# Fused attention and two feed-forward layers: the steps of a pass in another order, and twelve casts moved from ScalarE to VectorE

**Profile.** The page is one execution under the profiler, slowest core; times in us unless marked ns, Lnnn a source line. Parts: engine busy times, 40 slices in busy tenths (PEclk is TensorE's granted clock), DMA queues, the critical chain, the costliest instruction groups (busy, mean ns, idle before and its releaser), DMA issues.

```text
span 643.1 us, 10850 instructions
## 1 busy us (share of the span) xinstructions
PE 578.4 (90%) x3690; PEld 561.7 (87%) x3690; DVE 454.2 (71%) x663; ACT 360.8 (56%) x788; POOL 88.8 (14%) x105
## 2 busy tenths in 40 slices
PE   0756998979998979998979999699999999999994
PEld 1756988979998979998979999599999999999993
DVE  7767966976757977757977755756767767767662
ACT  1458664737664737655727654635556666656551
POOL 3451601320301320301310300000000000000000
PEclk9877999989999989999989999889999999999997
DMA  8972330523330523330521005500201202002002
GB/s 141 278 109 39 62 61 27 88 50 87 60 65 24 94 41 86 61 61 29 93 37 49 0 12 197 170 21 19 74 1 73 75 1 74 0 1 75 1 0 76
DMA packets 44438, 40.41 MB, mean 63 GB/s; under 512 B 2800, under 2 KB 42096, under 8 KB 44400
## 3 DMA queue, kind: packets, MB, share of 16 engines
q1 hardware_dynamic: 40944, 35.22, 24.8%
q10 hardware_dynamic: 3456, 4.72, 2.1%
HBM read 30.49 MB, written 9.44 MB: 62 GB/s over the span
## 4 chain that ended last, share of the span: by engine, by line
PE 37%; DVE 28%; ACT 14%; issue 10%; DMA 2%; SPq 1%; DVEq 0%; ACTq 0%
PE ps_mm L89 9%; PE ps_mm L91 8%; PE ps_mm L90 8%; DVE cv L800 5%; DVE gate L808 5%; DVE cv L803 4%; ACT cv L563 4%; DVE sqs L767 4%; ACT gate L569 4%; ACT h L555 2%; PE ps_y L940 2%; PE ps_y L941 2%; PE ps_y L942 2%; PE ps_scores L913 2%; DVE sq L762 2%
## 5 line engine op out<-in xcount | busy, mean ns | idle before, releaser
L485 ACT ACTIVATE xT<-ps_y 32x128 f32<-32x128 f32 (+2 forms) x216 | 58.1, 269 | 61.7 <-PE ps_y L942 55.6
L89 PE MATMUL ps_mm<-sqs,wv 128*128 128x384 f32 x192 | 67.8, 353 | 18.0 <-DVE sqs L767 17.4
L89 PE MATMUL ps_mm<-xm_k,wk 128*128 128x384 f32 x192 | 67.2, 350 | 0.0
L767 DVE TENSOR_TENSOR sqs<-sq,sqs 128x384 fp32r<-128x384 f32 x64 | 52.5, 823 | 20.3 <-ACT sqs L511 19.9
L91 PE MATMUL ps_mm<-sqs,wv 128*128 128x384 f32 x192 | 65.7, 342 | 0.0
L90 PE MATMUL ps_mm<-sqs,wv 128*128 128x384 f32 x192 | 65.4, 341 | 0.0
L91 PE MATMUL ps_mm<-xm_k,wk 128*128 128x384 f32 x192 | 64.5, 336 | 0.0
L90 PE MATMUL ps_mm<-xm_k,wk 128*128 128x384 f32 x192 | 64.4, 336 | 0.0
L434 POOL TENSOR_TENSOR qd<-raw,qd 112x512 f32<-112x512 f32 x24 | 28.7, 1197 | 255.4 <-DVE qd L714 255.4
L569 ACT ACTIVATE gate<-cv 128x768 f32<-128x768 f32 x32 | 27.1, 847 | 61.6 <-DVE cv L803 56.3
L89 PEld LDWEIGHTS ps_mm<-sqs,wv 128*128 128x128 f32 x192 | 36.5, 190 | 22.9 <-DVE sqs L767 22.8
(11 more groups left out here) (135 smaller groups left out, 1656.2 us busy)
## 6 DMA issues: line engine op xcount, KB each, us to landing
raw<-in_qka SPq DMA_DIRECT2D x48, 288.0 KB, 5.5
vraw<-in_v SPq DMA_DIRECT2D x24, 192.0 KB, 2.4
x_scratch<-rs ACTq DMA_DIRECT2D x24, 192.0 KB, 1.9
x<-x_scratch SPq DMA_DIRECT2D x12, 384.0 KB, 4.4
out_y<-ys SPq DMA_DIRECT2D x24, 192.0 KB, 2.1
sq_landing<-in_w_k SPq DMA_DIRECT2D x3, 512.0 KB, 9.4
stage<-in_w_in SPq DMA_DIRECT2D x3, 512.0 KB, 5.1
stage<-in_w_out SPq DMA_DIRECT2D x8, 192.0 KB, 3.2
```

Of the source, the lines that this page charges most:

```text
L89: nc.tensor.matmul(out_ap, w_hi, x_hi, start=first, stop=False)
L485: last = nc.scalar.activation(xT[q0:q0 + rows, g, 1 + c * CH:1 + (c + 1) * CH], ps_y[r0:r0 + rows, p * CH:(p + 1) * CH], ACT.Copy)
L767: nc.vector.tensor_tensor(sqs[1][:, n % GF, :], sq[n % 2][:, :], sqs[0][:, n % GF, :].bitcast(f32), ALU.subtract).then_inc(sq_lo, 1)
```

**Timings so far.**

| what | before |
|---|---|
| median of three runs | 644.59 us (642.99 to 646.43) |
| profiled execution, its span | 644.79 us, 643.1 us |
| TensorE busy | 578.4 us, 90% of the span |
| VectorE busy | 454.2 us, 71% |
| ScalarE busy | 360.8 us, 56% |
| GpSimd busy | 88.8 us, 14% |
| mean granted TensorE clock | 0.962 of full speed |

**Computes.**

```
state = alpha[t] * state + outer(k[t], v[t]);  y[t] = q[t] @ state        # attention, per head
xk = mu_k * x + (1 - mu_k) * x_prev;  xr = mu_r * x + (1 - mu_r) * x_prev  # layer 2
x2 = sigmoid(xr @ w_r) * (relu(xk @ w_k) ** 2 @ w_v)
h = relu(x2 @ w_in);  out = (h * sigmoid(conv3(h)) @ w_out)                # layer 3
```

**Modification.** The lists FRONT, BACK, START and LAST are written anew, with steps of their own for the scans (D), the last square of a half (Q), and the weights of layer 3 (W, Y, Z). Scans of a chunk stand ahead of the outputs of the one before, with two buffers for `after` and three for `qd`. The high part of a mix is cast on VectorE right behind the mix. High parts of w_in go from VectorE to ScalarE, low parts of w_k from GpSimd to VectorE, and some memsets from VectorE to GpSimd; the first loads wait for less. The core of the diff:

```
-FRONT = [("R", 0), ("A1", 3), ("R", 1), ("R", 2), ("A2", 3), ("K", 0), ("K", 1), ("A1", 4),
-         ("K", 2), ("K", 3), ("A2", 4), ("K", 4), ("K", 5), ("A1", 5), ("K", 6), ("K", 7), ("A2", 5), ("V", 0),
-         ("X", 6), ("X", 7), ("V", 1), ("X", 8), ("X", 9), ("V", 2), ("X", 10), ("X", 11), ("S", 2)]
-BACK = [("R", 3), ("R", 4), ("R", 5), ("K", 8), ("A1", 0), ("K", 9), ("K", 10), ("A2", 0), ("K", 11), ("A1", 1),
-        ("K", 12), ("K", 13), ("A2", 1), ("K", 14), ("A1", 2), ("K", 15), ("V", 3), ("A2", 2), ("X", 0), ("V", 4),
-        ("X", 1), ("X", 2), ("X", 3), ("V", 5), ("X", 4), ("X", 5), ("S", 5)]
+FRONT = [("R", 0), ("A1", 3), ("R", 1), ("R", 2), ("D", 4), ("A2", 3), ("K", 0), ("K", 1), ("A1", 4), ("K", 2),
+         ("D", 5), ("A2", 4), ("K", 3), ("K", 4), ("A1", 5), ("K", 5), ("A2", 5), ("K", 6), ("K", 7), ("Q", 7),
+         ("X", 6), ("X", 7), ("X", 8), ("V", 0), ("X", 9), ("X", 10), ("X", 11), ("V", 1)]
+BACK = [("D", 0), ("V", 2), ("S", 2), ("R", 3), ("R", 4), ("R", 5), ("K", 8), ("K", 9), ("A1", 0), ("K", 10), ("D", 1),
+        ("A2", 0), ("K", 11), ("A1", 1), ("K", 12), ("D", 2), ("A2", 1), ("K", 13), ("A1", 2), ("K", 14), ("D", 3),
+        ("A2", 2), ("K", 15), ("Q", 15), ("X", 0), ("X", 1), ("X", 2), ("V", 3), ("X", 3), ("X", 4), ("X", 5),
+        ("V", 4), ("V", 5), ("S", 5)]
-START = [(kind, c) for c in range(NC // 2) for kind in ("A1", "A2")] + [("X", m) for m in range(6)]
+START = [("D", 0), ("D", 1), ("A1", 0), ("D", 2), ("A2", 0), ("A1", 1), ("D", 3), ("A2", 1), ("A1", 2), ("A2", 2)]
+START += [("X", m) for m in range(6)]
-LAST = [step for step in BACK if step[0] in "RKVS" and step not in (("V", 4), ("V", 5), ("S", 5))]
-LAST += [("H", 0), ("V", 4), ("H", 1), ("V", 5), ("S", 5)]
+LAST = [step for step in BACK if step[0] in "RKVSQ" and step not in (("V", 4), ("V", 5), ("S", 5))]
+LAST[LAST.index(("K", 11)):LAST.index(("K", 11))] = [("W", 0)]
+LAST[LAST.index(("K", 12)):LAST.index(("K", 12))] = [("W", 1)]
+LAST[LAST.index(("K", 13)):LAST.index(("K", 13))] = [("W", 2)]
+LAST[LAST.index(("V", 3)):LAST.index(("V", 3))] = [("Y", 0)]
+LAST += [("V", 4), ("Z", 0), ("H", 0), ("V", 5), ("S", 5), ("H", 1)]
...
                     hold(sp, kd_done, b, NC, c - 2)
                     hold(sp, vpad_done, b, NC, c - 2)
-                    for a in range(2):
+                    for a in (1, 0):
+                        if isinstance(b, int) and c < 3 and a == 0:
+                            sp.wait_ge(gaps, c + 1)
+                            sp.wait_ge(raw0_zeros, 1)
                         sp.dma_start(raw[i][64 * a:64 * a + D, :, :, 0:CH], qka[b, c, a]).then_inc(raw_in[i], 16)
...
+                    nc.gpsimd.memset(raw[0][32:64, 0:3:2, :, 0:CH], 0.0).then_inc(raw0_zeros, 1)
...
-                def mix_high(b, m):
-                    half, r, g = m // 6, m // GD % 2, m % GD
-                    hold(act, mix_done, b, NX, NX + m + 1)
-                    hold(act, tile_done, b, NT, users(m))
...
-                    nc.scalar.activation(xm[r][0][:, g, half * TW:(half + 1) * TW], mix[m % NMIX][:, :],
-                                         ACT.Copy).then_inc(mix_hi, 1)
...
+                def wi_high(g):
+                    if g == 0:
+                        act.wait_ge(wi_in, 16 * GD)
+                        act.wait_ge(tile_done, NT * B + PLACE["R", 5] + 1)
+                    nc.scalar.activation(wi[0][:, g, :], stage2[:, g * FF:(g + 1) * FF], ACT.Copy).then_inc(w2_hi, 1)
...
-                    hold(dve, raw_in[c % 3], b, 64, 32 * (c // 3 + 1))
...
-                    hold(dve, state_done, b, NC - 1, c - 1 if c >= 1 else 0)
+                    hold(dve, raw_in[c % 3], b, 64, 32 * (c // 3 + 1))
+                    hold(dve, state_done, b, NC - 1, max(c - 2, 0))
+                    hold(dve, knat_ps, b, NC - 1, c - 1 if c >= 2 else 0)
...
+                def mix_high(b, m):
+                    half, r, g = m // 6, m // GD % 2, m % GD
+                    hold(dve, mix_done, b, NX, NX + m + 1)
+                    hold(dve, tile_done, b, NT, users(m))
...
+                    nc.vector.tensor_copy(xm[r][0][:, g, half * TW:(half + 1) * TW],
+                                          mix[m % NMIX][:, :]).then_inc(mix_hi, 1)
...
                             mixed(b, n)
-                            if n % 6:
-                                mix_low(b, n - 1)
-                            if n % 6 == 5:
-                                mix_low(b, n)
...
+                            mix_high(b, n)
+                            mix_low(b, n)
```

More of the change, by code:

```diff
@@ L97, in batch @@
     def batch(b, kind, n):
-        half = n // GF if kind == "K" else n // GD
-        return B if b is None else b if half else later(b)
+        half = n // GF if kind in "KQ" else n // GD
+        return B if b is None else b if half or (kind, n) in (("V", 2), ("S", 2)) else later(b)
     def row(t):
@@ L151, in network @@
                 vpad = [sb(f"vpad{i}", [P, NP, 2, PE2]) for i in range(2)]
-                after = sb("after", [ROWS, NP, GAP])
+                after = [sb(f"after{i}", [ROWS, NP, GAP]) for i in range(2)]
                 seeds = sb("seeds", [ROWS, NP, GAP])
                 starts = sb("starts", [ROWS, NP, GAP])
-                qd = [sb(f"qd{i}", [ROWS, NP, GAP]) for i in range(2)]
+                qd = [sb(f"qd{i}", [ROWS, NP, GAP]) for i in range(3)]
                 kd = [sb(f"kd{i}", [ROWS, NP, CH]) for i in range(2)]
@@ L251, in network @@
             w_hi_done = sem("w_hi_done")
-            w_lo_done = sem("w_lo_done")
+            w_lo_done = [sem(f"w_lo_done{i}") for i in range(3)]
             gaps = attention("gaps")
+            raw0_zeros = attention("raw0_zeros")
             excess_done = attention("excess_done")
@@ L266, in network @@
             probs_done = attention("probs_done")
+            probs_zeros = attention("probs_zeros")
             update_done = attention("update_done")
@@ L350, in _ @@
                     for c in range(NC):
-                        if c < 3:
-                            sp.wait_ge(gaps, c + 1)
                         load(0, c)
-                        if c == 1:
+                        if c == 2:
                             sp.dma_start(mus[:, :, :], mu).then_inc(mu_in, 16)
                             weights(wr)
-                        if c == 2:
                             weights(wk)
+                        if c == 3:
                             weights(wv)
@@ L405, in _ @@
             def _(pool):
+                if attends:
+                    nc.gpsimd.memset(raw[0][32:64, 0:3:2, :, 0:CH], 0.0).then_inc(raw0_zeros, 1)
+                    pool.wait_ge(raw0_zeros, 1)
                 nc.gpsimd.memset(xT[:, :, 0:1], 0.0).then_inc(consts, 1)
@@ L415, in _ @@
                     for s in state:
-                        nc.gpsimd.memset(s[:, :, :], 0.0)
+                        last = nc.gpsimd.memset(s[:, :, :], 0.0)
+                    last.then_inc(consts, 1)
                     for t in vpad:
-                        last = nc.gpsimd.memset(t[:, :, :, :], 0.0)
-                    last.then_inc(consts, 1)
+                        nc.gpsimd.memset(t[:, :, :, :], 0.0)
+                    for t in probs:
+                        last = nc.gpsimd.memset(t[:, :, :], 0.0)
+                    last.then_inc(probs_zeros, 1)
                 for s in stored:
@@ L426, in w_low @@
                     nc.gpsimd.tensor_tensor(parts[1][:, g, :], src, parts[0][:, g, :].bitcast(f32),
-                                            ALU.subtract).then_inc(w_lo_done, 1)
+                                            ALU.subtract).then_inc(w_lo_done[GROUP[id(parts)]], 1)
                 def queries(b, c):
-                    i = c % 2
+                    i, qds = c % 2, qd[c % 3]
                     hold(pool, decay_done, b, NC, c + 1)
+                    nc.gpsimd.tensor_tensor(qds[:, :, 1:GAP], raw[c % 3][:, 0, :, 0:CH], qds[:, :, 1:GAP],
+                                            ALU.mult).then_inc(qd_done, 1)
                     hold(pool, v_in[c % 3], b, 32, 16 * (c // 3 + 1))
                     hold(pool, y_done, b, NC, c - 1)
-                    nc.gpsimd.tensor_tensor(qd[i][:, :, 1:GAP], raw[c % 3][:, 0, :, 0:CH], qd[i][:, :, 1:GAP],
-                                            ALU.mult).then_inc(qd_done, 1)
                     wide_ones = ones[:, 0:D].unsqueeze(1).to_broadcast([P, NP, D])
@@ L443, in run @@
                 def run(b, steps):
[L444 to L447, removed]
                     for kind, n in steps:
-                        if att and kind == "A1" and n + 1 < NC:
-                            queries(b, n + 1)
-                        if first:
+                        if attends and kind == "D":
+                            queries(b, n)
+                        if isinstance(b, int):
                             for m in WEIGHT_STEPS.get((kind, n), ()):
-                                w_low(m)
```

(121 more changed lines are left out.)

10 lines of the change are left out of this document (2 added, 8 removed).

**After the run.** Change in run time: -2.9%.

The changed kernel takes 625.65 us (median of four, 624.84 to 626.74) beside 643.9 us for the one before (four runs too); the ratio is 0.9712, with a 95% interval of 0.9678 to 0.9745. The forecast was 626 us. The total came out as forecast; the places where the 18 us lie did not.

The account below looks back on a forecast made before the run. The prediction took TensorE to bound the looped passes nearly everywhere, starving in two places of each. Gains of 13.5 (loop), 3 (tail) and 2 (start) summed to 18.5 us, so 626 us, range 611 to 642.

Parts of the forecast that it names:

- The start: Before the loop, TensorE waits 14.5 us for first queries, 7.3 for first mix; moved memsets and split loads credited 2 us.
- The loop's gain: In the three looped passes, filling TensorE's two starved places and slow clock gives 4.5 us a pass, 13.5 in three.
- the rest of the order would take only a third back: VectorE stays close to full between K8 and K15, so only two thirds of 6.8 us a pass are credited.
- chunk 2's outputs fill the wait: In each looped pass, A2 2, ready TensorE work put ahead of K15 and V3, should fill their wait; no separate size.
- The last stretch: In the tail, ScalarE's w_out casts (2.98 us on the chain) now come behind the last square's high part: 3 us.
- The casts of the mixes: Twelve casts a looped pass leave ScalarE for VectorE, estimated 0.26 us each, 3.1 us a pass, where VectorE has idle time.
- the forecast's way to a slower kernel: VectorE, already full before V3, takes all 48 casts, fillers win nothing: 12.5 us, so 657 us; slower had chance 0.10.

**Why the prediction was right in its total and wrong in its parts.**

The main cause of the 18 us: the last stretch of layer 2, from the first tile R of its last half to layer 3's first use of w_out, went from 50.0 to 39.1 us by its new list of steps. In it the casts of w_in and w_out, and the parts of layer 3's first input, no longer keep VectorE and ScalarE from the squares that TensorE waits for. With that list and the engines of these casts alone put back as before, the stretch took 47.9 us and the kernel 637.99 us instead of 625.65. How much is w_in's and how much that input's was not tried apart. The start gave another 5.3 us, and the three looped passes 2.6 us.

- **The loop's gain was forecast as 13.5 us and was 2.6 us.** The prediction held that TensorE starves for 1.9 us at a pass's start and 3.5 us before the tiles V, with 1.4 us of slow clock behind, and that two thirds of these 6.8 us come back. Both places were filled: the wait before V3 went from 3.5 to 0.3 us, and the one at the start, which was for chunk 0's scans and queries and not for ScalarE's range check, from 2.0 us to 0.8. What failed is the step that the rest of the order would take only a third back. TensorE still waits 5.5 us a pass, as before. The scores of chunks 1 and 2 wait 2.9 us for scans that the new list puts only two of TensorE's blocks ahead of them, and chunk 5's outputs wait 1.5 us for VectorE's mask of their scores. With chunk 1's scans put ahead of the first tile K of the half, the largest of these waits (1.93 us) went away, the passes fell from 285.0 to 279.4 us and the kernel to 621.75 us. That chunk 2's outputs fill the wait is right only in part. With V3 put ahead of them and of three mixes again, the passes became 13.9 us longer, but V3's own wait came back to only 1.9 us, and 1.1 us of that were VectorE's last subtracts, which took 2.35 instead of 1.23 us next to GpSimd's products.
- **The last stretch was forecast as 3 us and was 10.9 us.** The prediction counted only the 2.98 us of w_out casts on the chain of waits. TensorE's wait behind these casts was 2.8 us, so the term fits that wait; but TensorE also stood idle for 3.9 us before it, behind VectorE's work for w_in and layer 3's first input, and its granted clock had averaged 0.90. After the change it was idle for nothing at a granted clock of 1.00, which gave 4.1 us more. Putting only the w_out casts ahead of the last square brought a wait of 7.5 us and a stretch of 49.3 us, more than the term, because w_out's load then landed later than the square was ready. The term should have been TensorE's idle time and slow time of the whole stretch, not one entry of the chain. The last 2.1 us of the 10.9 were not tried by themselves.
- **The start was forecast as 2 us and was 5.3 us.** The first scores begin 2.2 us earlier (12.3 us instead of 14.5), the size of the term. Behind them TensorE's waits for the matmuls of the new state fell from 8.1 to 5.2 us, and chunk 1's outputs took 2.8 us instead of 5.0, with a granted clock of 0.88 instead of 0.66 between 25 and 35 us; some 2 us were given back until the first tile R. None of this was tried alone. Moving the low parts of w_k from GpSimd to VectorE is not the reason: with them back on GpSimd the first tile R began at 48.1 us, against 48.4 us.
- **The casts of the mixes.** They were priced at 0.26 us each, by columns of a larger cast, and take 0.36 us, 4.3 us a pass. That VectorE's load decides the passes, the forecast's way to a slower kernel, did not hold: with the casts on ScalarE again the passes lost 1.6 us in all and the kernel took 623.81 us, not clearly different from 625.65 us. The casts that the title names are not what made the kernel faster.

So 18.5 us were forecast and 18.2 us measured because an excess of about 11 us in the loop met a shortfall of about 11 us in the last stretch and the start. That the total came out is luck; alone it would have confirmed a sum of which no large term was right.

**What to carry to other kernels.**

Price a wait that is to be filled together with what the filler displaces: read, for each step moved, how far ahead of its reader it now stands, because a wait that vanishes at one place can come back at another with the same total. Where an engine starves in a stretch, take its idle time in that stretch and the slow time behind it as the size of the term, and not the one entry that the chain shows. When a total agrees with a forecast, cut both traces at the same work and compare stretch by stretch before the reasons are believed.

**What the runs showed of the hardware that was not expected.**

A loop's return to its top can cost microseconds. With only the low parts of w_k made on GpSimd again, VectorE has three instructions and their waits fewer ahead of the loop, and the same ones in it. Yet VectorE stood still for 4.8 and 4.7 us at the two returns (at the first 2.27 us before the instruction of the loop's line and 2.11 us behind it), the instruction queue moved 38 packets instead of 29, the two passes behind took 102.4 and 102.3 us instead of 96.2 and 94.5, and the kernel 641.58 us. That the place of the code makes the difference is inferred from this; no run moved the code alone. In the changed kernel ScalarE has such a gap of 5.9 us at the same place, twice, and no wait of TensorE is put down to it; with the casts of the mixes on ScalarE again it is 0.6 us, with 19 packets.

The Trainium skill, on the page "Runtime: NRT & Kernel Launch", section "Instruction fetch mechanics", states that a taken branch whose target is not among the two pages of code held on the engine makes it fetch the page before it goes on. The gaps at the loop's return and the packets agree with it; no run here shows the size of a page.

Operations of VectorE took longer while GpSimd worked. In the middle pass of the kernel before, the subtract for a square's low part (128x384) took 0.55 to 0.56 us with no instruction of GpSimd at the same time and 0.94 to 1.49 us with one. The new order moved the meeting: over the three passes this subtract went from a mean of 0.885 us to 0.552, and the product into the state (48x192) from 0.430 to 0.945 us, so that the two together took 55.2 us before and 54.9 after. No run moved GpSimd's products alone.

After a wait TensorE also lost time by its clock. In the changed kernel's second pass the granted clock of the 3 us behind the 1.93 us wait for chunk 1's scans was 0.58:

```profile
209.50:212.50 3.00, 2.71 (x21) 2.51 (x22) 2.92 (x6) 0.48 (x2) 1.41 (x3) 0.58 0.00 0
```

In the first and third pass, with the same waits, the mean over the pass was 1.00. That is why the passes took 94.3, 96.2 and 94.5 us.
